# Gathering the attention mix behind the transposes: fewer, larger groups of matmuls

## The diff under test

In stage 1 the key tiles are mixed two at a time in slots 0, 2 and 4 of each half pass, in place of two in slot 0 and one in each of slots 1 to 4. In stage 2 the mix stands in slots 2, 8 and 10 with three key tiles each, in place of eight slots; the last step of that stage keeps its own table. In both stages the second half of the transposes moves from behind the mix (in stage 2 also from behind the spare products) to directly behind the first half. The waits ahead of the mix in stage 2 move with its first slots.

```diff
                 t = s % NT
-                return [0, 1] if t == 0 else [t + 1] if t < NT - 1 else []
+                return [t, t + 1] if t % 2 == 0 else []
...
                         if turns(p, s):
                             turn(p, s, 0, i)
+                            turn(p, s, 1, i)
                         if mixes_in(p):
                             weigh(p, s, i)
-                        if turns(p, s):
-                            turn(p, s, 1, i)
...
-            WEIGH = {0: [(0, 0)], 1: [(0, 1)], 2: [(0, 2)], 6: [(1, 0)], 7: [(1, 1)], 8: [(1, 2)], 9: [(1, 3)],
-                     10: [(1, 4), (1, 5)]}
+            WEIGH = {2: [(0, j) for j in range(HT)], 8: [(1, j) for j in range(HT)], 10: [(1, j) for j in range(HT, NT)]}
+            WEIGH_FIRST = {False: (2, 8), True: (0, 2)}
...
-                    if s == 0:
+                    if s == WEIGH_FIRST[g == LAST][0]:
                         pe.wait_ge(vg_kept, NT * (q // 2 + 1))
...
-                    if s == (2 if g == LAST else NT):
+                    if s == WEIGH_FIRST[g == LAST][1]:
...
                             turn(g, s, 0)
+                        if (g, (s, 1)) in c_turn.place:
+                            turn(g, s, 1)
                         if g >= 1:
                             weigh(g, s)
                         if s in spares_of(g):
                             fill_spare(g, s, spares_of(g)[s])
-                        if (g, (s, 1)) in c_turn.place:
-                            turn(g, s, 1)
```

## What the kernel has to compute

```python
# 1: attention within equal hash buckets
q_bits = (einsum('bhsd,dk->bhsk', q, proj) > 0); k_bits = ...
mask = q_bucket[:, :, :, None] == k_bucket[:, :, None, :]
scores = where(mask, scale * (q @ k.T), -1e9)
attn = softmax(scores); x = attn @ v            # 16 heads, S = 768, D = 64

# 2: four causal attention experts, gated by the top 2 of 4
for e in range(4):
    q, k, v = x @ wq[e], x @ wk[e], x @ wv[e]
    a = softmax(causal(scale * (q @ k.T)))
    ye = a @ v @ wo[e]
    out += gate[e] * ye

# 3: channel mix
k = maximum(xk @ w_k, 0); v = (k * k) @ w_v; r = sigmoid(xr @ w_r); out = r * v
```

## Baseline

| | |
|---|---|
| median of 3 runs | 622.3 us (621.46 to 622.39) |
| profiled execution | 623.56 us |
| its span | 621.7 us |
| busy in the span: PE, DVE, ACT | 571.0, 410.4, 318.9 us |
| PE busy, 60 to 110 us (stage 1) | 49.97 of 50 us |
| PE busy, 310 to 340 us (stage 2) | 27.65 of 30 us |
| PE busy, 340 to 385 us (stage 2) | 45.00 of 45 us |
| PE busy, 385 to 410 us (stage 2) | 23.64 of 25 us |
| VectorE's copy of a turned half, 128 x 384 | 556 ns each |
| ScalarE's exponential, 128 x 768 | 994 ns each |

### One profiled run, no edit

The page is one execution under the profiler, slowest core; times in us unless marked ns, Lnnn a source line. Parts: engine busy times, 40 slices in busy tenths (PEclk is TensorE's granted clock), DMA queues, the critical chain, the costliest instruction groups (busy, mean ns, idle before and its releaser), DMA issues. The chain is left out here.

```text
span 621.7 us, 9637 instructions
## 1 busy us (share of the span) xinstructions
PE 571.0 (92%) x3248; PEld 444.2 (71%) x3248; DVE 410.4 (66%) x796; ACT 318.9 (51%) x684; POOL 88.8 (14%) x97
## 2 busy tenths in 40 slices
PE   1979999999999999988989999977788989999997
PEld 1857676777677766577767878656676978988986
DVE  2797877787878788433454345546868897596472
ACT  2656777777776776434675534533652350340320
POOL 2060000000000011200050001012126340220000
PEclk9989999999999999989999999998989999999999
DMA  5554444343434453022322221100241100000001
GB/s 135 162 144 105 107 108 120 93 119 93 119 93 124 97 138 84 1 80 66 77 52 52 52 51 27 26 0 20 83 132 40 49 1 17 35 1 35 18 0 51
DMA packets 22161, 43.59 MB, mean 70 GB/s; under 512 B 3824, under 2 KB 7920, under 8 KB 22000
## 3 DMA queue, kind: packets, MB, share of 16 engines
q1 hardware_dynamic: 22128, 43.15, 26.6%
HBM read 16.79 MB, written 3.15 MB: 32 GB/s over the span
## 5 line engine op out<-in xcount | busy, mean ns | idle before, releaser
L571 ACT ACTIVATE prob<-score,sbias,ssc 128x768 f32<-128x768 f32 x96 | 95.5, 994 | 66.1 <-DVE sbias L638 41.0
L506 PEld LDWEIGHTS turned<-ident,prob 128*128 128x128 f32 x576 | 68.3, 142 | 50.6 <-issue 34.7
L635 DVE TENSOR_REDUCE smin<-score 128x1 f32<-128x768 f32 x96 | 91.3, 951 | 16.1 <-PE score L494 13.4
L506 PE MATMUL turned<-ident,prob 128*128 128x128 f32 x576 | 95.6, 282 | 3.1 <-DVE probT L653 2.4
L493 PE MATMUL score<-khh,qhl 128*128 128x384 f32 x192 | 71.8, 374 | 7.3 <-DMA qhl<-lo 6.1
L526 PE MATMUL mixed<-probT,v_nat 128*64 128x384 f32 x360 | 74.2, 507 | 0.0
L494 PE MATMUL score<-klm,qm 128*128 128x384 f32 x192 | 66.3, 345 | 0.0
L585 ACT COPY probT<-turned 128x384 f32<-128x384 f32 x128 | 59.2, 477 | 13.3 <-PE turned L506 12.2
L653 DVE COPY probT<-turned 128x384 f32<-128x384 f32 x64 | 35.6, 556 | 27.8 <-PE turned L506 27.8
L1398 PE MATMUL score<-m_h,wk_h 128*128 128x384 f32 x128 | 45.1, 353 | 8.5 <-DVE m_l L1516 4.5
L493 PEld LDWEIGHTS score<-khh,qhl 128*128 128x128 f32 x192 | 37.4, 195 | 9.6 <-issue 6.3
(11 more groups left out here) (166 smaller groups left out, 1228.5 us busy)
## 6 DMA issues: line engine op xcount, KB each, us to landing
khh<-qhl SPq DMA_DIRECT2D x32, 192.0 KB, 3.1
qk<-in_qT_dram SPq DMA_DIRECT2D x16, 192.0 KB, 3.2
qk<-in_kT_dram SPq DMA_DIRECT2D x16, 192.0 KB, 3.3
qm<-qhl SPq DMA_DIRECT2D x16, 192.0 KB, 3.5
klm<-lo SPq DMA_DIRECT2D x16, 192.0 KB, 3.7
qhl<-lo SPq DMA_DIRECT2D x16, 192.0 KB
v_nat<-in_v_dram SPq DMA_DIRECT2D x8, 384.0 KB, 3.3
out_dram<-res SPq DMA_DIRECT2D x12, 256.0 KB, 2.0
```

The costliest lines, as they stand in the source:

```text
L506: ins = pe.transpose(turned[half][:, j * P:(j + 1) * P], prob[s % 2][:, half, j * P:(j + 1) * P], ident[:, :])
L571: act.activation(prob[s % 2][:, :, :], score[s % 2][:, :, 0:HALF], ACT.Exp, bias=sbias[:, s % 2, :], scale=ssc[:, s % 2, :], accum_out=ssu ...
L635: dve.tensor_reduce(smin[:, b, :], score[b][:, :, 0:HALF], AX.XY, ALU.min).then_inc(min_ready, 1)
```

## On the chip

Change in run time: -1.6%.

The changed kernel takes 611.7 us (median of 4 runs, 610.55 to 613.12), the kernel before 622.15 us beside it (4 runs, 621.46 to 622.39): ratio 0.9835, 95% interval 0.981 to 0.986, so 1.4 to 1.9% faster. The profiled execution has a span of 611.2 us against 621.7.

What follows compares the result with a forecast made beforehand. The prediction took TensorE to bound the first attention stage, where slot length counts. It summed 622.3 - 6.5 (stage 1 groups) + 2.5 (VectorE waits) - 1.8 (experts' stage) = 616.5 us, 8 times in 10 between 611.5 and 621.

Steps and rivals of the forecast that it cites:

- Stage 1: 28 passes at 0.2 to 0.3 us: First attention stage, fourteen half passes beside scores: each loses two groups at 0.2 to 0.3 us, say 6.5 us saved.
- The wait for VectorE behind odd slots: First attention stage: second transposes wait for VectorE's copy, 0.3 us once or twice per pair, 2 to 3 us given back.
- The sum for stage 1, 4 us: First attention stage: 6.5 us saved by fewer groups, less 2.5 us given back to waits for VectorE.
- Stage 2: 15 passes at 0.2 us: Experts' stage: some 15 groups fewer at 0.2 us, 3 us, of which 1.5 to 2 us remain.
- The exponentials are released earlier.: Experts' stage: exponentials start sooner, as both transposes stand ahead of mixing and spare products; no size given.
- The way to a slower time: VectorE 0.3 us late beyond the saving at all 42 odd slots of seven pairs, 625 us; slower by over 0.2%: 0.09.

Runs made afterwards that it cites:

- moved copies: Changed kernel, with ScalarE instead of VectorE copying the second turned half behind slots 3 and 9, VectorE instead of ScalarE behind 2 and 8; 611.02 us.
- `lo` first: Kernel before with only the new grouping, and VectorE making the low part of the next operands before copying its turned half in slots 0 and 6; 615.45 us.

## Looking back

### Why the prediction was right, and which of its terms were mis-sized

**The main cause.** Of the 10.5 us between the two profiles, 8.8 us lie in stage 1 (3.85) and in the mixing steps of stage 2 (4.96). All but about 0.5 us of that comes about because TensorE, which was busy all the time in stage 1 and for 108.7 of 116.1 us in the mixing steps of stage 2, passes less often from full-width 128 x 128 transposes to 64-column mixing and back; the matmuls are the same. One such pass costs 0.28 us. Two runs show it, and in both TensorE hardly waits for anything. In one, the changed kernel got its two tiles put on either side of the second transposes, which is six passes more a pair of heads: the whole took 621.4 us, and a pair 30.61 us of stage 1. In the other, it kept its groups, and only some copies were exchanged between ScalarE and VectorE: a pair took 28.91 us. The difference is 1.70 us, 0.28 for each of the six. Against the kernel before, whose pair takes 29.96 us, the second run has four passes fewer and is 1.05 us shorter, 0.26 each. The Trainium skill, "TensorEngine Tiling (Array Packing)", section "Key Properties", states that a change of tiling mode, not just of tile, drains TensorE. The runs here agree that the change has a price: eight mixing matmuls in a row took 1.44 us and twice four took 0.80 each, so about 0.16 us is paid once for each group at its end; and six transposes ahead of mixing took 0.74 us from their start to the next, ahead of scores 0.58, so as much is paid at its start, 0.32 together and near the 0.28 measured. That the cost is a drain is not shown by the trace.

**Stage 1: 28 passes at 0.2 to 0.3 us, said to bring 6.5 us.** Right in mechanism, near in size. At 0.26 us it is 7.3 us over seven pairs. Part of it is lost at the end: from the first store of the seventh pair to the last store of the stage it took 26.31 us before and 26.78 after, 0.5 us more; what in the step without scores takes it was not followed further.

**The wait for VectorE behind odd slots (a slot is the work on one tile of 128 queries, twelve to a pair), said to give back 2 to 3 us.** Right. In slot 10 the second transposes wait 0.3 us for VectorE's copy of slot 9, which comes behind a minimum (952 ns) and the bias. With ScalarE making that copy the wait was gone and a pair took 28.91 in place of 29.24 us: 0.33 us a pair, 2.3 us over seven. It didn't come at every odd slot: hash products before slots 2 and 8 and the spread of the reciprocals before slot 4 fill the gaps there, and behind slots 5 and 11 ScalarE makes the copy. The sum for stage 1, 4 us, was met: 3.85 us between first and last store.

**Stage 2: 15 passes at 0.2 us, cut from 3 to 1.8 us since TensorE isn't full there.** This is the term that failed: the mixing steps got 4.96 us shorter. Two things were off. The price was set at 0.2 us, below the 0.3 us that the prediction's own rows gave. With the new groups alone, the second transposes left behind the mix, these steps took 111.6 us, 4.50 less than before, or 0.30 us for each of the 15 passes, near the 0.28 us of stage 1 (no run put passes back in stage 2). And the discount was wrong: idle time elsewhere in a stage doesn't absorb what is saved in the slots that are full. TensorE's busy time fell by 4.35 us and its idle time fell too, by 0.61. A saving must be discounted by what holds the slot in which it falls, not by the mean share of the stage.

**"The exponentials are released earlier."** This was given as a help in stage 2, with no figure. With both halves of the transposes moved forward and the groups as before, these steps took 115.6 us, 0.56 less; 0.41 of it lies in the last step, the one whose groups the change leaves alone. What the prediction had not seen is that the order is what lets the grouping pay in stage 1. With the order alone the kernel took 622.0 us, no change, and stage 1 took 207.51 us from its first store to its last, 1.5 more than before (206.04); with the grouping alone the kernel took 616.2 us and stage 1 206.02 us. With the second transposes behind a mix of two tiles VectorE idles up to 1.03 us for its copy at the head of each half pass, and then has both that copy and `lo`, the low part of the next operands, to make while short slots follow; slots 7 and 1 stretch from 1.36 us to 1.8 and 1.9. With the grouping alone, making `lo` ahead of the copy brought a pair from 29.91 to 29.62 us only, where 28.91 is what it takes without such waits, as TensorE then waited for the copy (13 times in six pairs, 5.6 us). So in stage 1 the two edits are worth 3.85 us together and nothing each.

**Stage 3, left out of the sum.** 1.5 of the 10.5 us of the two profiles lie there, where no instruction differs. The profile before has a stretch near 457 us at the lower of the clock's two levels, which that after lacks. Whether this is luck is not settled. Of 29 executions of the kernel before that ran beside the experiments, 18 had the mean granted clock of its profile, 0.983, and took longer than the 11 with 0.986 or more, on average by 1.2 us in one set of runs and by 2.3 us in the other; the four of the changed kernel had 0.986 to 0.988. So part of the measured gain may be clock, and the runs don't show whether the change has a hand in it.

**The way to a slower time**, VectorE late at all 42 odd slots, didn't happen: the long wait came once a pair. Its 625 us also doesn't follow from the prediction's other terms: 42 x 0.3 = 12.6 us on top of 622.3 - 6.5 - 1.8 gives 626.6.

In all, the forecast of 616.5 us was 4.8 us too high. By the profiles 3.2 us of that lie in stage 2 (1.8 forecast, 4.96 seen) and 1.5 us in the clock of stage 3; the sum came near because its terms for stage 1 were right, and it missed by what it had cut from stage 2 and what no term stood for.

### What to carry to other kernels

Where TensorE is full, price the places in its program where it changes between full-width and column-split work, by the start-to-start times of neighbouring rows: here each round trip cost 0.28 us, as much as three transposes in a row (six took 0.57). When groups grow larger, put what feeds the other engines ahead of the group and not behind it, or the copies behind it can eat the saving, as they did in the full stage 1 and hardly did in stage 2; an edit that brings nothing alone may be what makes the other one pay. And discount a saving by the wait in its own slot, not by a stage's mean busy share.

### What the runs showed that I had not expected

Stage 3 is the same code in all eight kernels, but took 192.4 to 193.2 us in four of the profiles and 194.7 to 195.4 us in the four others. The long ones are those in which the granted clock falls to the lower level (1.2 GHz) for some us between 445 and 461 us, up to 0.6 us after TensorE has been idle for 1.8 to 1.9 us, waiting for VectorE's `wr_l`. TensorE in the kernel before:

```profile
457.21 0.72 PE L1398 MATMUL turned<-wr_h,m_h 128*128 128x512 f32 x1 [1.90 <-DVE wr_l L1498]
457.72 0.63 PE L1398 MATMUL turned<-wr_h,m_l 128*128 128x512 f32 x1
458.15 0.63 PE L1398 MATMUL turned<-wr_l,m_h 128*128 128x512 f32 x1
```

Products start 0.43 us apart there and 0.23 us apart from 460.96 us on; eight of them are slow, about 1.6 us lost. With the order alone the same idle time stood at almost the same place, and the clock did not fall:

```profile
456.93 0.50 PE L1398 MATMUL turned<-wr_h,m_h 128*128 128x512 f32 x1 [1.90 <-DVE wr_l L1498]
```

So a gap of 1.9 us is followed by the low clock in some executions and not in others. The profiles part earlier, though: at the head of stage 3 TensorE is idle for 4.0 us in all eight, and the clock falls in all eight. Before, and then with the order alone:

```profile
429.40 0.41 PE L1398 MATMUL score<-m_h,wk_h 128*128 128x384 f32 x1 [4.00 <-DVE m_l L1516]
```

```profile
429.95 0.66 PE L1398 MATMUL score<-m_h,wk_h 128*128 128x384 f32 x1 [4.00 <-DVE m_l L1516]
```

In the four long ones TensorE resumes at full clock (0.41 us for the first product) and the clock falls 0.6 to 1.3 us later; in the four short ones it has fallen already (0.66 us). Full clock comes back 9.8 to 10.5 us after the start of stage 3 in the long ones and after 7.4 to 8.9 us in the short ones, and only in these does another one follow, some 20 us after its end. Why the first fall comes earlier or later, these runs don't show. Between stages 1 and 2 it is similar: a gap of 2.9 us stands in all eight, the clock falls behind it in six, and those take 44.4 to 45.1 us from the last store of stage 1 to the first `e_rinv`, against 43.8 us in the two others (moved copies, and `lo` first).

The Trainium skill, "TensorE: Matmul & The Clock Gate", Part 1, section "What's actually happening", says that one and the same kernel has more or fewer slow matmuls at its start from run to run. These profiles, of kernels that share stage 3, fit that, with 2 us between them and in the midst of a kernel; no kernel here has two profiles. The clock may be one reason why the medians of two kernels that differ by 2 us in stage 1 (611.7 and 611.0 us) have intervals that overlap, while their marks in stage 1 are told apart with ease.
